# One low part made ahead of the mixing step, and the last tile's middle steps one chunk sooner

### What is the reference?

```python
w = weight_gen - np.max(weight_gen, axis=-1, keepdims=True)
w = np.exp(w); w = w / (np.sum(w, axis=-1, keepdims=True) + 1e-09)
x_pad = np.concatenate([np.zeros((B, 6, D)), x], axis=1)
x = np.einsum('bshk,bskhg->bshg', w, x_pad[:, idx, :].reshape(B, S, 7, 8, 24))   # mixing
h = x @ moe_w_in                                                # first MLP
g = np.where(h >= 1, h, np.where(h <= -1, 0.0, (h + 1) ** 2 / 4))
x = g @ moe_w_out
h = x @ moe2_w_in                                               # second MLP
out = (h - np.tanh(h)) @ moe2_w_out
```

### Which lines change?

At slot 0 after a first-MLP half, VectorE now makes the low part of that half's last chunk before the slot's mixing step; it did so after it. The `mid` steps, on ScalarE and on VectorE, stand in slots 4, 4 and 5 for the last tile, and in 4, 5 and 6 as before for all others.

```diff
-        MID_AT = (4, 5, 6)
+        MID_AT, MID_SOON = (4, 5, 6), (4, 4, 5)
...
-                self.mid_sums = mid_sums
+                self.mid_sums, self.mid_at = mid_sums, MID_SOON if mid is not None and mid.s == TILES - 1 else MID_AT
...
# scalar engine, run()
-                        if ph.mid is not None and q == MID_AT[step]:
+                        if ph.mid is not None and q == ph.mid_at[step]:
                             mid(ph.mid.s, ph.mid.parity, step, ph.mid_sums, ph.n0)
...
# vector engine, run()
+                    if q == 0 and before is not None and before.kind == FIRST:
+                        lo(before, HC - 1)
                     for tile, steps, _ in ph.attention:
                         for step, slot in steps:
                             if slot == q:
...
                     if ph.kind == FIRST and q > 0:
                         lo(ph, q - 1)
-                    if q == 0 and before is not None and before.kind == FIRST:
-                        lo(before, HC - 1)
...
-                        if ph.mid is not None and q == MID_AT[step]:
+                        if ph.mid is not None and q == ph.mid_at[step]:
                             mid(ph.mid.s, ph.mid.parity, step, ph.mid_sums)
```

### What did one profiled run look like?

One profiled execution on the slowest core, in us unless ns is written; L12 is line 12 of the kernel. 1 busy time (PEld: TensorE's weight loads), 2 busy tenths in 40 slices (PEclk: granted clock), 3 DMA queues, 4 the chain that ended last, 5 costly groups with the idle time before them and its releaser, 6 DMA issues.

```text
span 1204.3 us, 15887 instructions
## 1 busy us (share of the span) xinstructions
PE 1188.3 (99%) x5266; PEld 978.9 (81%) x5266; DVE 1042.4 (87%) x1747; ACT 791.8 (66%) x1427; POOL 3.0 (0%) x9
## 2 busy tenths in 40 slices
PE   8989999999999999999999999999999999999998
PEld 7868888788888888888888888888888888888877
DVE  8999898897989989898898988979899898977765
ACT  5876666666666666667666666666666666667654
POOL 1000000000000000000000000000000000000000
PEclk9999999999999999999999999999999999999999
DMA  7320102011010101101011020110101010000001
GB/s 219 111 62 9 42 14 50 8 18 39 14 50 13 43 8 19 46 15 50 3 20 42 14 51 9 18 38 16 49 14 47 4 20 8 14 14 6 8 1 27
DMA packets 112422, 37.74 MB, mean 31 GB/s; under 512 B 101338, under 2 KB 107990, under 8 KB 112340
## 3 DMA queue, kind: packets, MB, share of 16 engines
q1 hardware_dynamic: 112196, 36.54, 12.7%
q10 hardware_dynamic: 144, 0.20, 0.0%
HBM read 24.89 MB, written 6.29 MB: 26 GB/s over the span
## 4 chain that ended last, share of the span: by engine, by line
DVE 59%; PE 20%; ACT 14%; issue 6%; DMA 0%; ACTq 0%; DVEq 0%
DVE act_lo L794 16%; DVE act_full L805 11%; PE hidden L426 10%; DVE act_full L822 9%; ACT act_hi L598 7%; DVE mixed L713 5%; DVE product L708 5%; DVE curve L802 4%; ACT curve L617 3%; PE sum_main L460 2%; PE sum_tail L461 2%; PE sum_tail L458 2%; PE sum_main L456 2%; PE sum_main L457 2%; ACT curve L610 1%
## 5 line engine op out<-in xcount | busy, mean ns | idle before, releaser
L598 ACT ACTIVATE act_hi<-act_full 128x512 fp32r<-128x512 f32 x512 | 323.2, 632 | 353.2 <-DVE act_full L805 246.1
L794 DVE TENSOR_TENSOR act_lo<-act_full,act_hi 128x512 fp32r<-128x512 f32 x512 | 349.6, 687 | 116.8 <-ACT act_hi L598 112.9
L426 PE MATMUL hidden<-in_hi,up_hi 128*128 128x512 f32 x512 | 201.0, 393 | 8.3 <-issue 4.7
L460 PE MATMUL sum_main<-act_lo,down_hi 128*128 128x512 f32 x511 | 200.7, 393 | 2.4 <-DVE act_lo L794 1.3
L426 PE MATMUL hidden<-in_tail,up_tail_hi 128*128 128x512 f32 x512 | 199.9, 390 | 0.2 <-DVE in_tail L733 0.2
L426 PE MATMUL hidden<-in_lo,up_hi 128*128 128x512 f32 x512 | 199.9, 390 | 0.0
L426 PE MATMUL hidden<-in_hi,up_lo 128*128 128x512 f32 x512 | 199.8, 390 | 0.0
L426 PE MATMUL hidden<-in_tail,up_tail_lo 128*128 128x512 f32 x512 | 199.6, 390 | 0.0
L456 PE MATMUL sum_main<-act_hi,down_hi 128*128 128x512 f32 x511 | 199.3, 390 | 0.0
L458 PE MATMUL sum_tail<-act_hi,down_tail 128*128 128x512 f32 x511 | 199.3, 390 | 0.0
L457 PE MATMUL sum_main<-act_hi,down_lo 128*128 128x512 f32 x511 | 199.3, 390 | 0.0
(11 more groups left out here) (97 smaller groups left out, 1049.8 us busy)
## 6 DMA issues: line engine op xcount, KB each, us to landing
x_win<-in_x SPq DMA_DIRECT2D x14, 960.0 KB
out<-raw_up SPq DMA_DIRECT2D x360, 16.0 KB, 1.5
in_lo<-result SPq DMA_DIRECT2D x224, 16.0 KB, 1.8
raw_down<-in_moe_w_out SPq DMA_DIRECT2D x8, 384.0 KB, 4.4
raw_up<-in_moe_w_in SPq DMA_DIRECT2D x8, 256.0 KB, 3.2
raw_up_tail<-in_moe_w_in SPq DMA_DIRECT2D x16, 128.0 KB, 4.0
logits<-in_weight_gen SPq DMA_DIRECT2D x16, 112.0 KB, 2.2
end_main<-result SPq DMA_DIRECT2D x112, 16.0 KB, 1.8
```

What stands on the lines that cost most here:

```text
L426: last = nc.tensor.matmul(bank[:, :], w[m][:, c * P:(c + 1) * P], v[m][b][:, :], start=k == 0, stop=k == 4)
L460: nc.tensor.matmul(main[:, :], down_hi[m][:, c, :], lo[:, :], start=False, stop=final)
L598: nc.scalar.activation(act_hi[q % 4][:, :], act_full[q % 2][:, :], ACT.Copy).then_inc(act_hi_ready, 1)
L794: nc.vector.tensor_tensor(act_lo[q % 4][:, :], act_full[q % 2][:, :], act_hi[q % 4][:, :].bitcast(FP32), ALU.subtract).then_inc(act_lo_rea ...
```

### How fast was the old version?

| what | value |
|---|---|
| time, median of 3 runs | 1207.15 us (1206.60 to 1207.58) |
| profiled execution: own time, span | 1206.13 us, 1204.3 us |
| granted TensorE clock, mean | 0.999 |
| TensorE matmul busy | 1188.3 us, 99% |
| VectorE busy | 1042.4 us, 87% |
| ScalarE busy | 791.8 us, 66% |
| matmuls in the stretch 404 to 477 us | 322 in 73.00 us |
| start of the `end` transpose (line 763), first body | 157.5 us |
| start of the same twelve bodies later | 1033.7 us |

### Did it help?

About level: a run takes 0.16% more time than it did.

The changed kernel took 1208.82 us (median of 22 runs), the kernel before 1206.79 us (22 runs beside it): ratio 1.0016, 95% interval 1.0009 to 1.0022. That is slower by 1.1 to 2.7 us, where 6 us of gain were predicted.

A forecast was written before the change was run, and what follows sets the result against it. The prediction took TensorE as the bound and added 5.2 us from the bodies and 1.0 us from the last tile to 6.2 us, keeping 6.0. It forecast 1201.2 us, between 1199.9 and 1203.8.

The forecast's parts named there:

- TensorE is the bound: Whole kernel: TensorE starts a matmul about every 0.227 us (322 in 73.00 us); VectorE, at 87%, matters only where TensorE catches up.
- the half microsecond: Prediction's check on twelve bodies: 73.0 us each where 320 matmuls want 72.5, so up to 0.5 us a body is stall.
- 13 x 0.4 = 5.2 us: First MLP's last chunk, once per body: removing TensorE's wait for the low part gains about 0.4 us in 13 bodies.
- The second low part has over 1 us of slack: Second of the pair of low parts, behind the mixing step in either order: needed a chunk (2.27 us) later.
- ScalarE is ready in time: At the moved low part: in the rows cited, ScalarE's high part is ready, so VectorE standing for it was held unlikely.
- strongest way to slower: High part late at the low part: VectorE stands 0.7 us, TensorE stalls 0.4 more per body, about 1212 us; slower 0.02.
- The last tile, 1.0 us: TensorE's wait for the last tile's input, 1157.24 to 1158.21 plus 0.11, goes whole with the input made one slot sooner.

### Why was the prediction wrong?

**The main cause.** The steady bodies of this kernel are paced by VectorE and ScalarE, which wait on one another in order, and not by TensorE, though TensorE is busy 99% of the span and VectorE 87%. Leaving one of ten matmuls out in ten bodies (72.6 us of TensorE's work) left the time at 1207.22 us beside 1206.76. Shortening one VectorE operation of 0.95 us per body gave 5.2 us. The change took away a wait of TensorE, which such a kernel gives back at the next place, and made VectorE wait 0.19 us for ScalarE in each of 13 bodies: 2.5 us. The earlier steps of the last tile gave about 1.1 us back, and the changed kernel ended 1.1 to 2.7 us slower.

**"TensorE is the bound": the step that failed.** It was read from the pace of matmuls (0.227 us, 322 in 73.00 us). But a body took 73.0 us where 320 matmuls want 72.5, and both numbers have to be explained. I took the half microsecond for TensorE's waits. It is the amount by which VectorE's and ScalarE's round is longer: over twelve bodies the starts of `act_full` lie 73.01 us apart on average before the change, 73.03 with fewer matmuls, 73.25 after the change, and 72.59 with the shortened VectorE operation. The profile before had two signs of it. The chain that ended last put 59% on VectorE and 20% on TensorE. And in the bodies ScalarE never began a chunk's curve sooner than 2.88 us after the chunk's first up matmul, though the five matmuls end within 1.30 us: the two engines never caught up with TensorE, so its waits could not hold them up. (The other thing that ScalarE needs from TensorE in the bodies, a free `act_hi` buffer, was there at least 2.2 us ahead of each high part.) The chunk that comes nearest to it in one body of the kernel before, its first and its last up matmul and its curve (start, us):

```profile
409.77 0.39 PE L426 MATMUL hidden<-in_hi,up_hi 128*128 128x512 f32 x1
410.67 0.39 PE L426 MATMUL hidden<-in_tail,up_tail_lo 128*128 128x512 f32 x1
...
412.65 0.58 ACT L610 ACTIVATE curve<-hidden 128x512 f32<-128x512 f32 x1
```

The Trainium skill says in Perfetto Trace Analysis, section Identifying the Most-Contended Engine, that the busy share of matmuls is not a good measure of how close a kernel is to roofline. Here the share was near the truth about TensorE's own room: its matmuls want 72.5 of a body's 73.0 us, 99%. But it did not tell which engine paces, as a tenth of the matmuls could go without a gain.

**"13 x 0.4 = 5.2 us": a true wait with a false worth.** The wait was there and was removed. With it removed and VectorE's order at the other boundary left as it was, the kernel took 1206.29 us beside 1206.76 (ratio 0.9986 to 1.0004), the 1.1 us of the last tile included. After the change TensorE stands at four chunks a body for a full PSUM bank (a `hidden` buffer that VectorE has yet to read), each of which takes about 2.4 us instead of 2.27, the pace of VectorE's slots with a mixing step in the first MLP.

**"The second low part has over 1 us of slack", and ScalarE is ready in time: right at one boundary, and not looked at in the other.** There are two boundaries per body at which a first-MLP half ends. Ahead of the second MLP's first half, two transposes of the end steps stand in the slots before, the high part is ready, and VectorE needs 2.64 us from `act_full` to `act_full` in either order. Ahead of its second half the high part is ready only 0.18 us after VectorE gets there, and 2.67 us became 2.86. With the low part moved at this boundary alone the kernel took 1208.77 us beside 1206.53, though TensorE's matmul there has over 2 us of slack. The prediction named this as its strongest way to slower, but with 0.7 us of wait and a stall of TensorE behind it, and dismissed it on rows of the other boundary.

**The last tile, 1.0 us: right.** With these steps moved alone the kernel took 1205.67 us beside 1206.76, 1.1 us less. TensorE is what paces the end of the program: VectorE's last mixing step starts at 1055.71 us, and from 1133.64 us on ScalarE waits for TensorE's matmuls (0.54 us at 1138.17), which the trace shows nowhere in the bodies. So a wait taken from TensorE there counts.

**What stays open.** VectorE also slips now and then in the slot behind the one in which ScalarE reads an input that has just been transferred: 1.1 us in the profiled execution after the change, against the one of before. ScalarE's waits for these transfers were 1.4 us in two cases before, 1.9 us in two after, and 3.1 us in four with the low part moved at the first boundary alone, together with the last tile's steps. They seem to vary without the change too: they were 2.2 us in two with the last tile's steps alone, and 2.5 us in two with fewer matmuls, where VectorE's order is that of before. But each is a single profiled execution, and whether the change makes the transfers later was not tried. By the medians the effects don't quite add either (1209.04 with the low part alone, less 1.1 for the last tile, is 1207.9, and the whole change took 1208.82); the intervals are wide enough for that. And with the shortened VectorE operation a body takes 72.59 us, about the 72.5 that its matmuls want: what a still shorter round of VectorE would give was not tried.

### What carries over to other kernels?

Before a wait is priced, ask whether the engine that waits paces that stretch: look whether its consumers ever wait for it, and compare the period of each engine's round with its own work. If the consumers always lag, the waiting engine is a follower, and its stalls move to the next full buffer. And an operation that an engine does while it would otherwise wait for another's answer can be nearly free: in the second MLP's slots of the kernel before, a mixing step of 0.95 us lengthens VectorE's slot only from 1.99 to 2.07 us (in the first MLP's from 2.00 to 2.40). Move it out of such a place, and the engine waits there with nothing to do.

### What did the runs show of the hardware?

A matmul that follows a wait is recorded longer than its neighbours: at the 13 waits for `act_lo` before the change 0.50 us instead of 0.39, and the next one starts 0.34 us after it instead of 0.23. So each of these waits cost TensorE about 0.11 us beyond its own length. In a body paced by VectorE even that costs nothing: after the change 52 waits fell in 13 bodies, and VectorE's rows didn't slip at their chunks.
